# Products of ones in TensorE's pauses, and a new order of all engines in the beginning and in the first tile

## What was changed

- The order of all engines' instructions up to the first tile is new: on ScalarE and GpSimd the splits of w_out's pieces go behind the rounding of x and the first taps, the copy of the second unit's transposed probabilities goes ahead of the third w_val split; the fourth unit's maxima, exponentials and products go behind the gate or the normalization; the first piece of w_ch2 is loaded and split before the first tile, and later steps split the next one.
- The scores of the fourth unit (U = 3) lie in columns 384 to 511 of the two z and the two scores banks, and no longer in two accumulator banks; its transposed probabilities lie in a scores bank.
- VectorE scales the third unit's probabilities instead of GpSimd.
- The first normalization takes its moments and its rows from the PSUM accumulators; it no longer waits for copies to y.
- The first hidden block (`up_first`) makes its products in the order hi·hi, hi·lo, lo·hi over all k, with waits of their own.
- `keep_busy(count)` issues products of a tile of ones of 128x512 into m1; it stands at more places, with 3, 4, 4, 4, 3, 2 and 3 products instead of 4.
- The loads go out in a new order, and pieces of weights use other staging slots. `W1_AT` gives other steps to the splits of w_ch1's pieces.

```diff
...
-W1_AT = {0: 2, 1: 2, 2: 1, 3: 2, 4: 1, 9: 1, 10: 2, 11: 1}
+W1_AT = {1: 2, 2: 1, 3: 2, 4: 2, 6: 1, 8: 1, 9: 2, 10: 1}
 assert EARLY + sum(W1_AT.values()) == PIECES
...
-        def scores_of(U):
-            return (z if U == 1 else accs if U == SUB else scores)[:, 0:2, :]
+        def scores_at(U, half, hh):
+            if U == SUB:
+                col = TILE + hh % 2 * WIN
+                return (scores if half else z)[:, hh // 2, col:col + WIN]
+            return (z if U == 1 else scores)[:, half, hh * WIN:(hh + 1) * WIN]
...
...
             return m1[:, :] if n > 0 else acc[s]
         def y_source(n, s):
-            return y[n % 2][:, s, :] if n > 0 or s < SUB - 1 else acc[s]
+            return y[n % 2][:, s, :] if n > 0 else acc[s]
         def xt_bank(n, s):
             if n == 0:
-                return [z[:, 1, :], z[:, 0, :], acc[0]][s]
+                return [z[:, 0, :], z[:, 1, :], acc[0]][s]
             return [m1[:, :], scores[:, 0, :], scores[:, 1, :]][s]
...
+            load_v(0)
             sp.wait_ge(qk_in[1], 32)
-            load_v(0)
             load_piece(0)
+            load_piece(1)
             sp.wait_ge(qk_in[2], 32)
             load_v(1)
-            load_piece(1)
+            load_piece(2)
             sp.wait_ge(v_in[0], 16)
-            load_piece(2)
+            load_v(2)
             load_piece(3)
             sp.dma_start(conv[:], conv_t).then_inc(conv_here, 16)
             sp.dma_start(g_ln[:], g_t).then_inc(gain_here, 16)
-            sp.wait_ge(raw_in[1], 16)
-            load_v(2)
+            sp.wait_ge(raw_in[stage_of(1)], 16)
             load_qk(3)
-            sp.wait_ge(raw_in[3], 16)
-            for n in range(KB, 2 * KB):
+            sp.wait_ge(v_in[1], 16)
+            load_piece(KB)
+            sp.wait_ge(v_in[2], 16)
+            for n in range(KB + 1, 2 * KB):
                 load_piece(n)
             for n in range(2 * KB, EARLY - 1):
                 load_piece(n)
             load_v(3)
             load_piece(EARLY - 1)
+            load_piece(EARLY)
+            load_w2_raw(0)
+            load_w2_raw(1)
             load_qk(4)
             load_v(4)
             load_w2_raw(2)
             load_w2_raw(3)
-            for n in range(EARLY, EARLY + SUB):
+            for n in range(EARLY + 1, EARLY + SUB):
                 load_piece(n)
-            load_w2_raw(0)
-            load_w2_raw(1)
...
-                    pe.wait_ge(first_t_done, 2)
+                    pe.wait_ge(xraw_done, SUB)
                 else:
                     wait(pe, sub_done, U if U > 2 else U - 1)
+                if U == FIRST:
...
...
                 if U == 0:
                     pe.wait_ge(ident_here, 16)
                 if U == SUB:
-                    pe.wait_ge(gate_done, KB)
+                    pe.wait_ge(h_done, KB)
                 for i in range(HH):
                     cols = slice(i * P, (i + 1) * P)
                     last = pe.transpose(first_t_bank(U)[:, cols],
...
-                    if s == 0:
+                    if s < 2:
                         pe.wait_ge(gate_done, KB)
-                    elif s == 1:
-                        pe.wait_ge(first_t_done, FIRST)
+                        pe.wait_ge(sub_done, FIRST)
                     else:
                         pe.wait_ge(yout_done, 1)
...
+                last.then_inc(ch1_done, 1)
+            def up_first():
+                pe.wait_ge(xthi_done, SUB)
+                pe.wait_ge(xtlo_done, 1)
+                cols, dst = slice(0, P), z[:, 0, 0:TILE]
+                pe.wait_ge(w_hi_done, EARLY)
+                for k in range(KB):
+                    pe.matmul(dst, w1[0][:, k, cols], xt_hi[:, k, :], start=k == 0, stop=False)
+                pe.wait_ge(xtlo_done, SUB)
+                for k in range(KB):
+                    pe.matmul(dst, w1[0][:, k, cols], xt_lo[:, k, :], start=False, stop=False)
+                lo_wait(pe, EARLY - 1)
+                for k in range(KB):
+                    last = pe.matmul(dst, w1[1][:, k, cols], xt_hi[:, k, :], start=False, stop=k == KB - 1)
                 last.then_inc(ch1_done, 1)
             def down(t, j):
...
...
             pe.wait_ge(ones_done, 1)
             keep_busy(7)
             qk(0)
+            keep_busy(3)
+            qk(1)
             keep_busy(4)
-            qk(1)
             qk(2)
+            keep_busy(4)
             transpose_first(0)
+            keep_busy(4)
             pv_first(0)
+            keep_busy(3)
             transpose_first(1)
+            keep_busy(2)
             transpose_first(2)
             pv_first(1)
             pv_first(2)
             qk(3)
+            keep_busy(3)
             val_first()
             for k in range(2):
                 for s in range(SUB):
...
             for s in range(SUB):
                 project_part(s, 2)
                 project_part(s, 3)
-                if s == 1:
-                    transpose_first(3)
+            transpose_xn(0, 0)
+            transpose_first(3)
+            transpose_xn(0, 1)
+            transpose_xn(0, 2)
             pv_first(3)
-            for s in range(SUB):
-                transpose_xn(0, s)
             qk(4)
             for t in range(NT):
                 n = t + 1
                 for s in range(NB):
-                    up(t, s)
+                    if t == 0 and s == 0:
+                        up_first()
+                    else:
+                        up(t, s)
                     if s in pv_at(t):
                         pv(pv_at(t)[s])
                     if s in qk_at(t):
...
-                if n == 0 and s == SUB - 1:
-                    act.wait_ge(xn_done, SUB)
+                if n == 0:
+                    act.wait_ge(xn_done, s + 1)
                 act.activation(y[n % 2][:, s, :], y_bank(n, s), ACT.Copy).then_inc(yout_done, 1)
             def round_xt(n, s):
...
...
             exps(2)
             split_hi(0)
             split_hi(1)
+            first_t_to_sbuf(1)
             split_hi(2)
-            first_t_to_sbuf(1)
+            first_t_to_sbuf(2)
             round_x(0)
-            first_t_to_sbuf(2)
             split_hi(3)
-            split_hi(4)
-            split_hi(5)
             round_x(1)
             round_x(2)
             first_tap(0, 0)
             first_tap(0, 1)
-            exps(3)
-            split_hi(6)
+            split_hi(4)
+            split_hi(5)
             gate_sigmoid(0, 0)
             first_tap(0, 2)
+            split_hi(6)
             split_hi(7)
             gate_sigmoid(0, 1)
             round_h(0, 0)
...
+            exps(3)
             split_hi(10)
             split_hi(11)
             y_to_sbuf(0, 0)
+            round_xt(0, 0)
             first_t_to_sbuf(3)
+            round_xt(0, 1)
+            round_xt(0, 2)
             y_to_sbuf(0, 1)
-            for s in range(SUB):
-                round_xt(0, s)
-            y_to_sbuf(0, SUB - 1)
+            y_to_sbuf(0, 2)
+            split_w2_hi(0)
             round_x(3)
             exps(4)
             w1_next = EARLY
...
                 for s in range(NB):
                     relu_hi(t, s)
                     if t == 0:
-                        split_w2_hi(s)
+                        if s < NB - 1:
+                            split_w2_hi(s + 1)
                         for _ in range(W1_AT.get(s, 0)):
                             split_hi(w1_next)
                             w1_next += 1
...
+            def scale_third():
+                dve.wait_ge(inv_done, SUB)
+                dve.wait_ge(norm_done, SUB - 1)
+                inv = row_inv[:, 0, :].rearrange("p (h one) -> p h one", one=1).broadcast_to([P, H, WIN])
+                dve.tensor_tensor(probs_of(2), probs_of(2), inv, ALU.mult).then_inc(norm_done, 1)
             def transpose_probs(U, pair):
...
...
             def moments(n, s):
                 at = SUB * n + s
-                dve.wait_ge(y_done if at == SUB - 1 else yout_done, at + 1)
+                dve.wait_ge(y_done if n == 0 else yout_done, at + 1)
                 dve.bn_stats(stats[:, s, :], y_source(n, s)).then_inc(bn_done, 1)
                 dve.wait_ge(bn_done, at + 1)
                 dve.memset(wait_carrier[:], 0.0)
...
...
             maxes(2)
             inverses(1)
             inverses(2)
+            scale_third()
             x_to_sbuf(0)
             split_lo(2)
-            split_lo(3)
             x_to_sbuf(1)
             x_to_sbuf(2)
-            maxes(3)
+            split_lo(3)
             convolve(0, 0)
             convolve(0, 1)
             apply_gate(0, 0)
...
             apply_gate(0, 3)
+            maxes(3)
+            moments(0, 0)
             inverses(3)
-            halo(1)
-            moments(0, 0)
             moments(0, 1)
             normalize(0, 0)
             moments(0, 2)
...
             normalize(0, 2)
             for s in range(SUB):
                 xt_lo_part(0, s)
+            halo(1)
             x_to_sbuf(3)
```

(67 more changed lines are left out.)

## What the kernel has to compute

```python
def reference(q, k, v, mem_k, mem_v, w_val, conv_w, w_out, g_ln, w_ch1, w_ch2):   # B, H, S, D = 4, 8, 768, 64
    for c in range(S // 32):                     # attention in chunks of 32 queries
        k_ctx = k[:, :, max(0, 32*c - 16):min(S, 32*c + 40)]     # and v_ctx from v in the same way
        k_full, v_full = concat([mem_k, k_ctx]), concat([mem_v, v_ctx])   # 8 memory keys in front
        a = softmax(q[:, :, 32*c:32*c + 32] @ k_full.T / sqrt(D))
        out[:, :, 32*c:32*c + 32] = a @ v_full
    x = out as (B, S, 512)
    gate = sigmoid(sum(conv_w[i] * x shifted by 4 - i rows for i in range(5)))
    x = (gate * (x @ w_val)) @ w_out
    xn = (x - mean(x)) / sqrt(var(x) + 1e-6) * g_ln
    return x + maximum(xn @ w_ch1, 0) @ w_ch2    # 512 -> 2048 -> 512
```

## The kernel as it stood

| | |
|---|---|
| median of 3 runs | 760.71 us (760.45 to 760.81) |
| profiled execution | 760.15 us, span 758.4 us |
| TensorE (PE) busy | 742.5 us, 98% of the span |
| VectorE, ScalarE, GpSimd busy | 385.5, 220.7, 155.8 us |
| TensorE's mean granted clock | 0.991 of full speed |
| chain that ended last | PE 93%, DMA 3%, all else 4% |

### One profiled run, no edit

The page is one execution under the profiler, slowest core; times in us unless marked ns, Lnnn a source line. Parts: engine busy times, 40 slices in busy tenths (PEclk is TensorE's granted clock), DMA queues, the critical chain, the costliest instruction groups (busy, mean ns, idle before and its releaser), DMA issues.

```text
span 758.4 us, 14114 instructions
## 1 busy us (share of the span) xinstructions
PE 742.5 (98%) x5915; PEld 664.2 (88%) x5915; DVE 385.5 (51%) x780; ACT 220.7 (29%) x396; POOL 155.8 (21%) x147
## 2 busy tenths in 40 slices
PE   6979999999999999999999999999999999999998
PEld 4868998989889898888988899888998989989997
DVE  5865853666346654467435664355743655123112
ACT  3766452322212322123221231213221222112110
POOL 3758454211211112011120111101111111100000
PEclk8799999999999999999999999999999999999999
DMA  7846943564244622455242642435423432225341
GB/s 248 286 132 219 337 145 121 179 225 139 85 139 145 212 99 75 151 182 166 84 136 89 207 167 84 135 107 191 141 86 101 154 112 84 83 94 169 112 138 70
DMA packets 37870, 110.56 MB, mean 146 GB/s; under 512 B 4528, under 2 KB 4656, under 8 KB 37808
## 3 DMA queue, kind: packets, MB, share of 16 engines
q1 hardware_dynamic: 37808, 109.67, 43.9%
HBM read 94.97 MB, written 14.68 MB: 145 GB/s over the span
## 4 chain that ended last, share of the span: by engine, by line
PE 93%; DMA 3%; POOL 1%; issue 1%; DVE 1%; ACT 1%; SPq 0%; POOLq 0%; DVEq 0%; ACTq 0%
PE acc L421 12%; PE acc L423 12%; PE acc L422 12%; PE z L421 12%; PE z L423 11%; PE z L422 11%; PE m L421 5%; PE m L423 5%; PE m L422 5%; PE m L486 3%; PE scores L438 2%; PE scores L563 1%; DMA v<-in_v_first 1%; DMA k<-in_k_t 1%; DMA stage<-in_w_val 1%
## 5 line engine op out<-in xcount | busy, mean ns | idle before, releaser
L938 DVE SCALAR_TENSOR_TENSOR hid_lo<-z,hid_hi 128x384 fp32r<-128x384 f32 x128 | 71.3, 557 | 277.2 <-ACT hid_hi L739 277.0
L421 PE MATMUL z<-xt_hi,w_hi 128*128 128x384 f32 x512 | 173.5, 339 | 1.4 <-POOL w_lo L1020 0.7
L423 PE MATMUL z<-xt_hi,w_lo 128*128 128x384 f32 x512 | 172.3, 337 | 0.0
L422 PE MATMUL z<-xt_lo,w_hi 128*128 128x384 f32 x512 | 172.1, 336 | 0.0
L739 ACT ACTIVATE hid_hi<-z 128x384 fp32r<-128x384 f32 x128 | 62.8, 491 | 347.3 <-PE z L423 347.3
L421 PE MATMUL acc<-w,hid_hi 128*128 128x512 f32 x384 | 153.7, 400 | 2.3 <-issue 2.3
L423 PE MATMUL acc<-w,hid_lo 128*128 128x512 f32 x384 | 151.6, 395 | 0.0
L422 PE MATMUL acc<-w,hid_hi 128*128 128x512 f32 x384 | 151.3, 394 | 0.0
L421 PEld LDWEIGHTS z<-xt_hi,w_hi 128*128 128x128 f32 x512 | 96.2, 188 | 8.0 <-POOL w_lo L1020 1.2
L422 PEld LDWEIGHTS z<-xt_lo,w_hi 128*128 128x128 f32 x512 | 96.2, 188 | 5.3
L423 PEld LDWEIGHTS z<-xt_hi,w_lo 128*128 128x128 f32 x512 | 96.2, 188 | 0.0
(11 more groups left out here) (138 smaller groups left out, 850.6 us busy)
## 6 DMA issues: line engine op xcount, KB each, us to landing
w<-w_kept SPq DMA_DIRECT2D x112, 512.0 KB, 3.3
k<-in_k_t SPq DMA_DIRECT2D x23, 384.0 KB, 5.5
w_kept<-w SPq DMA_DIRECT2D x16, 512.0 KB, 5.0
v<-in_v_w SPq DMA_DIRECT2D x20, 384.0 KB, 5.0
out_y<-y SPq DMA_DIRECT2D x24, 256.0 KB, 4.5
q<-in_q_t SPq DMA_DIRECT2D x23, 256.0 KB, 5.0
stage<-in_w SPq DMA_DIRECT2D x18, 256.0 KB, 4.6
y<-in_w SPq DMA_DIRECT2D x14, 256.0 KB, 4.1
```

The costliest lines, as they stand in the source:

```text
L421: pe.matmul(dst, sh, mh, start=first, stop=False)
L422: pe.matmul(dst, sh, ml, start=False, stop=False)
L423: return pe.matmul(dst, sl, mh, start=False, stop=last)
L938: dve.scalar_tensor_tensor(hid_lo[j % 2][:], z[:, j % 2, 0:TILE], 0.0, hid_hi[j % 2][:].bitcast(F32), ALU.max, ALU.subtract).then_inc(hidl ...
```

## Expected

TensorE was taken to bound the kernel, hardly pausing after 60 us, so only the start and first tile could give time. Minus 3.6, minus 0.7, minus 2.3 and plus 1.4 summed to minus 5.2: 755.5 us, range 751.5 to 758.7.

## Timing with the edit

Run time stayed within half a per cent, up by 0.44%.

The changed kernel takes 764.64 us (median of 6 runs, 762.11 to 766.58); the kernel before, in as many runs beside it, 760.76 us. The ratio of the two is 1.0044, with a 95% interval of 1.0025 to 1.0063: it is slower by 3.9 us. The profiled execution took 765.82 us.

The account below looks back on a forecast made before the run.

Parts of the forecast that it names:

- The largest gain, 3.6 us from a sooner rounding of x: Start: ScalarE's rounded x ready at 20.8 us, 3.6 us sooner; the convolution starts behind it and paces the gate: minus 3.6.
- the later split of the last w_ch1 piece: First tile, fifth hidden block: last w_1 piece moves from ScalarE's step 1 to 3, GpSimd has 1.3 us each: plus 1.4.
- The products of ones hold the clock, and the batches of values cost less: 15 to 25 us: clock mostly 1.00 instead of 0.50, so two batches of 1.9 us cost nearer 1.1.
- Normalization, minus 0.7: Before the first hidden product: normalization loses a copy and a wait, but the fourth unit's products follow it: minus 0.7.
- The w2 part is made earlier, minus 2.3: First second-layer product, idle 2.34 us until GpSimd's w2 part ends; that part is made earlier: minus 2.3.
- The way to a slower kernel that the prediction named: First tile: w_1, w_2 parts come no sooner, gain waited away, two new stalls of about 1 us: 762.7 us; slower 0.07.

## Looking back

### Why the prediction was wrong

755.5 us was forecast, 5.2 us faster; the kernel became 3.9 us slower. Two steps of the prediction failed. The largest gain, 3.6 us from a sooner rounding of x that the value products and the convolution would follow, did not come: they followed the fourth unit's scores, and the last projection product came 1.6 us later (point 2). And the later split of the last w_ch1 piece, priced at 1.4 us, cost 4.8 (point 1).

That second step, the new list of steps for the splits of w_ch1, is the main cause of the slower time: it is the largest single loss. The fifth hidden block needs four pieces, and the fourth of them is now split at step 3, behind the rounding of that step's hidden block on ScalarE, and behind a w_ch2 part and the scaling of the sixth unit's probabilities on GpSimd. TensorE stood idle for 3.0 us, and its clock fell to half, so that the block's 12 products took 3.7 us (72.69 to 76.40) instead of 2.1. With the old list put back alone, the changed kernel took 761.77 us, as the kernel before (ratio 1.0004); with the new list alone, the kernel before took 767.31 us (ratio 1.0074). It is not the only cause: with the new list kept and only the added products of ones taken out, the changed kernel took 762.26 us (ratio 1.0007). The wait of 3.0 us was still there, but TensorE reached the first second-layer product 2.4 us sooner than in the kernel before.

1. *The last w_1 (w_ch1) piece moves to step 3, plus 1.4.* The mechanism was right, and its size was wrong by more than three times. One split of 1.3 us was counted. The chain that begins when the fourth hidden block's products end is longer: ScalarE rounds that block, splits w_ch2, splits the piece and scales it; GpSimd does a w_ch2 part (1.29 us), 1.04 us of scaling with a wait ahead of it, and only then the piece. It was ready at 72.6 us; in the kernel before it was ready at 63.2, 5.7 us before TensorE used it. And no price was set on the clock, about 1.6 us. From the fifth to the sixth unit's values the kernel before took 14.62 us, the changed one 19.42: plus 4.8. The clock did not fall every time: with the loads of w_out held back, TensorE waited the same 3.00 us, the clock stayed at 1.00, and the stretch took 17.86 us, plus 3.2. What decides it was not tested.

2. *X is rounded 3.6 us sooner and the convolution follows, minus 3.6.* This is the largest miss, 5.2 us. The rounding ended at 22.08 us instead of 24.37, but nothing followed it. The value products stand behind the fourth unit's scores in TensorE's order. And these scores now share the convolution's banks, so a line of the change, which the diff shown ahead leaves out and the prediction passed over, has the first taps wait for them:

```diff
                     if n == 0:
                         act.wait_ge(conv_here, 16)
+                        act.wait_ge(qk_done, FIRST)
```

These scores stopped 3.20 us for a block of TensorE's instructions (see the last section). So the value products began at 27.52 us instead of 24.43, the taps at 26.30 instead of 24.28, and the last projection product at 44.48 instead of 42.93: plus 1.6 (timelines of PE before, then after).

```profile
42.93 0.40 PE L423 MATMUL acc<-wo_hi,h_lo 128*128 128x512 f32 x1
```

```profile
44.48 0.39 PE L437 MATMUL acc<-wo_hi,h_lo 128*128 128x512 f32 x1
```

Which of the two ways sets that product is not separated: TensorE worked on from 27.52 us, and the last low part of the gated x, ready at 41.14, was used at 41.20. Both begin behind the pause.

3. *The products of ones hold the clock, and the batches of values cost less.* They did hold it: 1.00 from 15 to 20 us, where it was 0.50. This was worth nothing: TensorE was busy 3.46 of these 5 us instead of 3.45, as the batches ran faster only into the end of an instruction block. Behind the second pause the clock was 0.50 anyway (25 to 27 us), and the last three products of ones, in front of the value products, took from 26.07 to 27.52. Without the added ones the kernel took 762.26 us, 2.4 less. How much of this is their own time and how much the shift of the borders between blocks by 16 to 19 products, was not separated.

4. *Normalization, minus 0.7.* From the last projection product to the first hidden one it took 6.58 us before and 7.46 after: plus 0.9. Up to the end of the last transposes 0.4 us was gained (4.68 instead of 5.09), as the copy left the chain. But behind them now stand the fourth unit's values and the fifth's scores, 2.8 us of products (49.16 to 51.94), where 1.5 us passed before.

5. *The w2 part is made earlier, minus 2.3.* Right. From the first hidden product to the first second-layer one it took 6.77 us before and 4.28 after: minus 2.5.

6. Not foreseen: the fifth unit's inverses were moved behind the first hidden block's low part, and its values now wait 0.73 us: plus 0.7.

The way to a slower kernel that the prediction named, a gain of the beginning waited away in the first tile and two new stalls of about 1 us on top (762.7 us), had the place right: there was one stall of 3.0 us and its clock. But there was no gain to wait away: the first hidden product came 2.4 us later (51.94 us instead of 49.51). The differences between the two timelines, 1.6 + 0.9 - 2.5 + 0.7 + 4.8, give 5.5 us, as the spans do (758.4 and 763.9); the medians lie 3.9 us apart, since the profiled execution was 1.2 us above the median of its kernel after, and 0.6 us below it before. With the old list and without the added ones the kernel took 760.57 us, no faster than before (ratio 0.9993): the rest of the change was ahead by 2.7 us at the first second-layer product, and 1.8 us of that was lost at the fifth unit's values. There the old list's two pieces at step 0 hold ScalarE up, and VectorE's transposes of these probabilities, which the change moved behind the second hidden block's low part, begin 1.1 us after GpSimd has scaled them (56.01 instead of 54.91 us). The old list without this move of the transposes was not tried.

### What to carry to other kernels

When work on a helping engine is moved to a later step, write down everything that stands ahead of it in that step on each engine of the chain, and price the clock behind the wait: here the same wait of 3.0 us cost 3.2 us where the clock stayed and 4.8 where it fell to half. A pause in the middle of a batch that has no waits in it is read by counting instructions, not by looking for a releaser; a batch of small products made faster may, as here, only reach the next instruction block sooner. And a bank that two stages now share is a new dependency, to be looked for among the waits that the diff adds.

### What the runs showed of the hardware

TensorE's pauses "<- issue" within batches are its wait for instructions: 1.54 us in the second unit's values and 3.20 us in the fourth unit's scores. The page of the profile after has 47 instruction packets and 0.77 MB, 16.4 KB each, for 5934 products and as many weight loads, about 252 instructions to a packet. The two pauses lie 10 + 64 + 53 = 127 products apart, 254 instructions. 42 instructions put in at the start moved both forward by 21 products, from behind products 54 and 53 to behind 33 and 32. A third place fits too: 127 products ahead of the first pause lies product 4 of the first unit's values, and behind it TensorE stopped 1.27 us in the changed kernel with the old list (in the changed kernel itself it did not); without the added ones, 11 of which stand ahead of that batch, it stopped there behind product 15. With the weights' loads held back the second pause fell from 3.20 to 0.42 us, and the packet came at 20 to 21 us instead of 23 to 24. Not every border stops TensorE: without the added ones, at half clock (0.50 from 15 to 20 us, DMA share 0.98), the third unit's values ran through, though by the same count a border falls behind their product 6. That the queue is TensorE's own is inferred from these counts.

The Trainium skill, "Runtime: NRT & Kernel Launch", section "Instruction fetch mechanics", says that instructions come over a DMA queue of the engine's own in blocks of 16 KiB, 256 instructions, and that the cost of a border is mostly hidden. The trace agrees on the blocks (16.4 KB and about 252 instructions each); with the DMA busy (0.96 from 15 to 20 us, 0.74 from 20 to 25) and batches of 128 instructions in about 1 us the border was not hidden, but cost 1.54 and 3.20 us.
